# First attention ahead of the next preparation, no idle products, compact state, staggered VectorE operations

## The chip, the core and the metric

The kernel runs on one core of one Trainium2 chip. Its engines are TensorE (PE; its weight loads are PEld), VectorE (DVE), ScalarE (ACT), GpSimd (POOL) and SyncE (SP), which issues DMAs. The metric is the device time of one execution in microseconds (us), as a median over runs.

## The reference

Three layers follow one another. Shapes: batch 4, 8 heads, 768 steps, 48 channels per head; 3072 tokens of 384 values.

```python
# attention with a complex, decaying state per head (48 x 48), step by step
scale = np.minimum(mag, 0.999) / (mag + 1e-06)          # mag = |a_re + i a_im|
ar, ai = (a_re * scale)[t], (a_im * scale)[t]
S_re, S_im = ar * S_re - ai * S_im + outer(k[t], v[t]), ar * S_im + ai * S_re
y[t] = q[t] @ S_re
...
x = ((x @ w_a) * (x @ w_b)) @ w_out                     # dense layer, 384 -> 1536 -> 384
...
# tokens with x @ w_skip > 0 go to their best of 8 experts; the others pass unchanged
out = x + gate * (np.maximum(x @ w1[e], 0) @ w2[e])
```

## The kernel before, in words

The sequence of each batch is cut in two halves of three chunks of 128 steps. A half of a batch is a **slot**: eight slots, 0 to 7, in that order, `u = 2 * b + par`. Slots 0, 1, 6 and 7 are written out, slots 2 to 5 are a loop (`slots_of`, L170). Each engine has its own program for a slot, written by hand; engines meet in semaphores, and each runs its own list strictly in order.

Before a slot's attention its q and k are turned by the products of the gates over time. This **preparation** is a long chain on VectorE with squares, logarithms and exponentials on ScalarE between. It works on three **parts** (`PARTS`, 384 columns each): `squares` (L592), `magnitude` (L853), `root` (L604), `newton` (L859), `inverse` (L616), `scale` (L867), `scaled`, `first_gates`, `pair_products`, `pair_sums`, `next_pairs` (L905, three steps), `block_totals`, `carry`, `spread` (L932), `squares2` (L624), `norm` (L981), `inverse2` (L631) and `factors` (L986), whose last four instructions per part (L998 to L1003) write the turned k and q and count `k_made` and `q_made`. `link` (L835) is an instruction followed by a wait for its own end; `mark` has no wait. The preparation of slot u+1 runs during slot u, its first steps for u+2 (`ahead`) at the end of slot u. A fourth head pair lies in spare partitions of the three parts; SP moves it by DMA to columns of its own (`move_last_pair`, L236, four DMAs per part), counted in `moved`.

TensorE's slot (L480 to L528) is, per chunk j: `scores` (L383), two `turn_keys` (transposes, L406), `adds` (k times v, the chunk's addition to the state, L418), `values` (L433, scores times v, plus q times the carried state `zst`). ScalarE copies the transposed keys (L682) and, as `high_part` (L687), the result to fp32r; VectorE masks the scores (`masked`, L1108), adds the state (`added`, L1127 or L1129), turns it (`state`, L1144), writes `zst` (`state_out`, L1154) and computes `low_part` (L1115), the rest of the result, for which the next chunk's scores wait (`x_split`). The carried state has 112 partitions, head v of a pair in partitions from 64v; a value block of 32 channels that spans both heads (`mixed`) reads it over all 112, so the tile has zeros beside each head's own 48 columns.

The dense layer is threaded through the slots, twelve blocks of 128 hidden channels per slot: `up` (layer one, L339, nine products each for a and b), ScalarE's copies `gate` (L658), GpSimd's product (L1238), `down` (L366). Blocks 8 to 11 of a slot run beside the next slot's attention; slot 0 has only its own first eight, all after its attention. ScalarE's list puts `squares2` and `inverse2` of the next preparation and `squares` and `root` of the one after between the copies of these blocks (L737 to L762).

The start, 0 to 86 us: loads, the first preparation, the dense weights split in a high and a low half by TensorE and ScalarE, and `w_out` turned and multiplied with the gate weights (`turn_out`, `out_logits`, L573 to L578). In it TensorE also runs products whose results nobody reads: one `warm` (L563) after each of the twelve `out_logits`, and in slot 0 `warm` (L377) 10, 10 and 20 times after the first three pairs of the first scores, 3 after each `turn_keys` and 4 after each `values`. In slot 0 VectorE's order (L1158 on) mixes the attention's steps with the preparation of slot 1:

```python
                masked(0); prep("newton", 2); prep("scale", 0); added(0); state(0); low_part(0); state_out(0)
                prep("scale", 1); masked(1); prep("scale", 2); prep("scaled"); added(1); state(1); low_part(1); state_out(1)
                prep("first_gates"); prep("pair_products"); masked(2); prep("pair_sums"); added(2)
                prep("next_pairs", 1); prep("next_pairs", 2); low_part(2); prep("next_pairs", 3); ...
```

The experts follow after slot 8, which has only the last blocks of the dense layer.

Of the kernel before, what the change touches and what calls it, by code (L numbers as in the profile page):

```python
# [14 lines left out]
P = 128  # L15
# [86 lines left out]
def gated_attention(nc, s, con, lg, shared, slots, q_t, k_t, are_t, aim_t, v_t, w_a, w_b, w_out, w9, w1, w2, consts, token_ids, out):  # L102
# [5 lines left out]
    with ExitStack() as ctx:  # L108
# [17 lines left out]
        zst = sb("zst", [P, 2, PAIRS, 2 * D])  # L126
# [65 lines left out]
        def _(sp):  # L192
# [98 lines left out]
            def slot(b, par):  # L291
# [8 lines left out]
                if static and u == NU - 1:  # L300
                    sp.wait_ge(s["q_made"], 2 * GRP * NU)
                    sp.wait_ge(s["k_made"], 2 * GRP * NU)
                    sp.wait_ge(s["z_ready"], 2 * (2 * CU - 1) * B)
                    sp.dma_start(expert_w1(shared), w1[0].rearrange("(k p) f -> p k f", p=P)).then_inc(s["ld_w1"], 16)
# [21 lines left out]
        def _(pe):  # L326
            def slot(b, par):
# [55 lines left out]
                def scores(j):  # L383
# [7 lines left out]
                    for pr in range(PAIRS):  # L391
# [11 lines left out]
                        if j == 0 and pr < GRP:  # L403
                            warm((10, 10, 20)[pr])
# [13 lines left out]
                def adds(j):  # L418
# [3 lines left out]
                    if par == 1 or j > 0:  # L422
                        pe.wait_ge(s["z_ready"], 2 * (2 * CU - 1) * b + 2 * (CU * par + j))
                    for c in range(2):
                        for pr in range(PAIRS):
                            heads = vt[:, par, j, pr * LANES:(pr + 1) * LANES]
                            for v in range(2):
                                own = slice(HOFF * v, HOFF * v + D)
                                mm = pe.matmul(ps[own, UB + c, (2 * pr + v) * D:(2 * pr + v + 1) * D], ktn[:, c, pr, own], heads[:, own],
                                               start=True, stop=True, tile_position=(0, HOFF * v))  # L430
                    mm.then_inc(s["u_ready"], 1)

                def values(j):  # L433
# [19 lines left out]
                    if carried:  # L453
                        for x in range(3):
# [3 lines left out]
                            for c, t in enumerate((q, qi)):  # L458
                                for quad in range(4):
# [3 lines left out]
                                    mm = pe.matmul(block(n), zst[rows, c, pr, n % 3 * QUAD:(n % 3 + 1) * QUAD], lanes(t, pr, j, v), start=False,  # L463
# [99 lines left out]
            def warm(n):  # L563

                for i in range(n):
                    pe.matmul(ps[:, SC, 0:TG], wah[:, i % KC, 0:P], wah[:, i % KC, 0:TG], start=True, stop=True)

# [6 lines left out]
            for f in range(NF1):  # L574
# [3 lines left out]
                warm(1)  # L578
# [4 lines left out]
        def _(act):  # L583
# [40 lines left out]
            def squares2(w, par, i):  # L624

                x = PARTS[i]
                act.wait_ge(s["prodd"], GRP * w + i + 1)
# [11 lines left out]
            def slot(b, par):  # L639
# [64 lines left out]
                if has_att:  # L704
                    keys(0, 0)
                gate(0, 0)
                prep(inverse, 0)
                if has_att:
                    keys(0, 1)
                gate(0, 1)  # L710
                prep(inverse, 1)
                if has_att:
                    high_part(0)
                prep(inverse, 2)
                gate(1, 0)

                if has_att:
                    keys(1, 0)
                gate(1, 1)
                if has_att:  # L720
                    keys(1, 1)
                if has_att:
                    high_part(1)
                gate(2, 0)
                gate(2, 1)

                if has_att:
                    keys(2, 0)
                    keys(2, 1)
                gate(3, 0)  # L730
                if has_att:
                    high_part(2)
                gate(3, 1)
# [88 lines left out]
            for i in range(GRP):  # L822
                root(1, 1, i)
# [4 lines left out]
        def _(dve):  # L828
# [7 lines left out]
            def link(ins):  # L836

                mark(ins)
                dve.wait_ge(s["dv"], base[0] + count[0])

            def preparation(w, par):
# [16 lines left out]

                def newton(i):  # L859

                    x = PARTS[i]
                    dve.wait_ge(s["y0"], GRP * w + i + 1)
                    link(dve.scalar_tensor_tensor(g1[:, x], g1[:, x], -0.5, t0[:, x], ALU.mult, ALU.mult))
                    link(dve.scalar_tensor_tensor(t1[:, x], g1[:, x], 1.5, t1[:, x], ALU.add, ALU.mult))
                    dve.tensor_tensor(t0[:, x], t0[:, x], t1[:, x], ALU.mult).then_inc(s["mag"], 1)

                def scale(i):  # L867

                    x = PARTS[i]
                    dve.wait_ge(s["r0"], GRP * w + i + 1)  # L870
                    link(dve.scalar_tensor_tensor(t1[:, x], t0[:, x], 1e-6, g1[:, x], ALU.add, ALU.mult))
                    link(dve.scalar_tensor_tensor(t1[:, x], t1[:, x], 2.0, g1[:, x], ALU.subtract, ALU.mult))
                    link(dve.scalar_tensor_tensor(t1[:, x], t0[:, x], 0.999, t1[:, x], ALU.min, ALU.mult))
# [58 lines left out]
                def spread(part):  # L932
# [7 lines left out]
                    m = [[scratch(g2, 0), scratch(g2, 1)],  # L940
                         [scratch(g1, part), scratch(g0, part)]]
# [3 lines left out]
                    for x in range(2):  # L945
                        for c in range(2):
                            (link if x and c else mark)(dve.tensor_tensor(m[x][c], now[c], was[x], ALU.mult))
                    mark(dve.tensor_tensor(now[0], m[0][0], m[1][1], ALU.subtract))
                    link(dve.tensor_tensor(now[1], m[0][1], m[1][0], ALU.add))
                    dve.nop().then_inc(s["prodd"], 1)  # L950
# [35 lines left out]
                def factors(i):  # L986

                    x = PARTS[i]
                    dve.wait_ge(s["nr0"], GRP * w + i + 1)
                    dve.tensor_tensor(g2[:, x], g0[:, x], g1[:, x], ALU.mult).then_inc(s["re_free"], 1)  # L990
                    dve.wait_ge(s["re_free"], GRP * w + i + 1)
                    link(dve.scalar_tensor_tensor(g1[:, x], g2[:, x], 2.0, g1[:, x], ALU.subtract, ALU.mult))
# [4 lines left out]
                    link(dve.scalar_tensor_tensor(kh[:, :, 1], kh[:, :, 1], -1.0, rh[:, :, 1], ALU.mult, ALU.mult))  # L997
# [7 lines left out]
                def spreads():  # L1005
                    for part in range(GRP):
                        spread(part)
# [6 lines left out]
                return {"magnitude": magnitude, "newton": newton, "scale": scale, "scaled": scaled, "first_gates": first_gates,  # L1014
# [65 lines left out]
            def slot(b, par):  # L1080
# [38 lines left out]
                def added(j):  # L1119
# [3 lines left out]
                    for v in range(2):  # L1123
                        p = slice(HOFF * v, HOFF * v + D)
                        more = ps[p, UB:UB + 2, 0:DM].rearrange("p c (a e) -> p c a e", a=PAIRS)[:, :, :, v * D:(v + 1) * D]
                        if begins or ends:
                            dve.tensor_copy(wst[p], more).then_inc(s["u_added"], 1)  # L1127
                        else:
                            dve.tensor_tensor(wst[p], more, zst[p, :, :, v * D:(v + 1) * D], ALU.add)\  # L1129
                               .then_inc(s["u_added"], 1)  # L1130
# [16 lines left out]
                def state_out(j):  # L1147
# [555 lines left out]
```

## Time and profile before

| | us |
|---|---|
| median of 3 runs | 940.11 (939.25 to 947.06) |
| the profiled execution | 941.88 |
| its span, first to last instruction | 940.1 |
| TensorE, VectorE, ScalarE busy in the span | 869.5, 687.8, 367.9 |

The profile is of one execution, by the hardware's profiler. A row of the timeline is start, duration, engine, line of the kernel, operation, tile written and read, shape and count, and in brackets the idle time of the engine before it and what ended it. Matmuls are pipelined, so a row's duration is more than its share of the engine's time. The granted clock is a share of 2.4 GHz and has two levels, 1 and 0.5.

### The profile page before, as it was taken

To read this page: it belongs to the slowest core of one execution; us is meant where nothing else is said; L and a number is where in the kernel's file an instruction comes from. 1 tells how busy PE (TensorE), PEld (TensorE's weight loads), DVE (VectorE), ACT (ScalarE), POOL (GpSimd) and SP (SyncE) were. 2 spreads that over 40 slices of the span, in tenths; PEclk is the share of its full clock that TensorE was granted. 3 is DMA by queue.
4 is the path that set the end of the run, shared out by engine and by line. 5 is a ranking of instruction groups with operands and counts; after the bars stand their busy time and mean duration, and the time that the engine had idled before them with its cause. 6 is when DMAs were issued, how large, how long until landed. Compare 5 with 4: busy or idle time off the path is not lost. (4 is left out here: it accounts for less than half of the span.)

```text
span 940.1 us, 18542 instructions
## 1 busy us (share of the span) xinstructions
PE 869.5 (92%) x7046; PEld 735.7 (78%) x7046; DVE 687.8 (73%) x1421; ACT 367.9 (39%) x817; POOL 147.3 (16%) x144
## 2 busy tenths in 40 slices
PE   0898889999999999989989999999999984999997
PEld 0597678788877777878878778877878864999997
DVE  5975998899799879969997998999233005876761
ACT  5654125324523532443245245324222124554541
POOL 1000012011111210211111012111101651011011
PEclk9958999999999999999999999999999995999999
DMA  9928262073127205420821262011127424576540
GB/s 226 208 83 220 49 105 68 19 143 83 46 58 146 60 27 115 103 48 27 177 52 35 59 144 69 19 60 47 39 86 241 145 88 146 203 240 234 186 157 27
DMA packets 82592, 100.78 MB, mean 107 GB/s; under 512 B 33638, under 2 KB 75256, under 8 KB 82496
## 3 DMA queue, kind: packets, MB, share of 16 engines
q1 hardware_dynamic: 66256, 76.29, 31.5%
q10 hardware_dynamic: 13680, 18.68, 7.1%
q0 software_dynamic: 2560, 4.51, 1.3%
q8 instruction: 61, 1.00, 0.5%
q14 instruction: 35, 0.29, 0.1%
HBM read 82.32 MB, written 15.77 MB: 104 GB/s over the span
## 5 line engine op out<-in xcount | busy, mean ns | idle before, releaser
L366 PE MATMUL ps<-s_wo,s_gsb 128*128 128x393 f32 x576 | 205.8, 495 | 0.0
L1238 POOL TENSOR_TENSOR s_gsb<-s_asb,s_bsb 128x384 f32<-128x384 f32 x96 | 104.6, 1090 | 573.5 <-ACT s_bsb L658 573.5
L366 PEld LDWEIGHTS ps<-s_wo,s_gsb 128*128 128x128 f32 x576 | 106.2, 190 | 58.3 <-POOL s_gsb L1238 3.2
L350 PE MATMUL ps<-s_xh,s_wah 128*128 128x384 f32 x288 | 86.5, 409 | 13.1 <-ACT s_asb L658 9.4
L658 ACT COPY s_asb<-ps 128x384 f32<-128x384 f32 x96 | 45.6, 475 | 107.2 <-PE ps L350 106.2
L350 PEld LDWEIGHTS ps<-s_xh,s_wah 128*128 128x128 f32 x288 | 51.0, 190 | 35.4 <-ACT s_asb L658 14.0
L658 ACT COPY s_bsb<-ps 128x384 f32<-128x384 f32 x96 | 45.6, 475 | 64.6 <-PE ps L350 64.5
L350 PE MATMUL ps<-s_xh,s_wbh 128*128 128x384 f32 x288 | 68.5, 347 | 0.0
L350 PE MATMUL ps<-s_xh,s_wal 128*128 128x384 f32 x288 | 66.7, 340 | 0.0
L350 PE MATMUL ps<-s_xl,s_wah 128*128 128x384 f32 x288 | 66.5, 340 | 0.0
L350 PE MATMUL ps<-s_xl,s_wbh 128*128 128x384 f32 x288 | 66.3, 339 | 0.0
L1108 DVE TENSOR_TENSOR s_att<-ps,con 128x512 f32<-128x512 f32 x48 | 30.8, 683 | 48.4 <-PE ps L399 41.2
L350 PE MATMUL ps<-s_xh,s_wbl 128*128 128x384 f32 x288 | 65.8, 337 | 0.0
L682 ACT COPY s_ktn<-ps 128x448 f32<-128x448 f32 x48 | 25.5, 531 | 85.1 <-PE ps L413 85.1
L350 PEld LDWEIGHTS ps<-s_xh,s_wal 128*128 128x128 f32 x288 | 52.4, 191 | 0.0
L350 PEld LDWEIGHTS ps<-s_xl,s_wbh 128*128 128x128 f32 x288 | 52.2, 191 | 0.0
L350 PEld LDWEIGHTS ps<-s_xh,s_wbh 128*128 128x128 f32 x288 | 51.0, 191 | 1.4 <-issue 1.4
L350 PEld LDWEIGHTS ps<-s_xl,s_wah 128*128 128x128 f32 x288 | 51.8, 189 | 0.0
L350 PEld LDWEIGHTS ps<-s_xh,s_wbl 128*128 128x128 f32 x288 | 51.5, 189 | 0.0
L399 PE MATMUL ps<-s_qk 48*128 48x128 f32 x384 | 41.9, 295 | 8.1 <-DVE s_xl L1115 4.5
L1418 PE MATMUL eps<-e_w2h,e_hh 128*128 128x384 f32 x128 | 43.4, 339 | 0.0
L1418 PE MATMUL eps<-e_w2h,e_hl 128*128 128x384 f32 x128 | 42.8, 334 | 0.0
(236 smaller groups left out, 1815.7 us busy)
## 6 DMA issues: line engine op xcount, KB each, us to landing
s_wo<-in_w_out ACTq DMA_DIRECT2D x95, 192.0 KB, 2.4
s_tp<-in_w SPq DMA_DIRECT2D x8, 1536.0 KB, 7.1
s_gim<-in_w SPq DMA_DIRECT2D x8, 1536.0 KB, 6.9
s_vt<-in_v_t SPq DMA_DIRECT2D x16, 288.0 KB, 7.1
out_rows<-s_x SPq DMA_DIRECT2D x21, 192.0 KB, 3.8
s_gim<-in_aim_t SPq DMA_DIRECT2D x16, 216.0 KB, 3.2
s_gre<-in_are_t SPq DMA_DIRECT2D x16, 216.0 KB, 4.4
s_qk<-in_k_t SPq DMA_DIRECT2D x16, 216.0 KB, 3.9
```

Source lines behind the costliest of these rows:

```text
L350: mm = pe.matmul(ps[:, bank, 0:TG], w_[:, c, f * P:(f + 1) * P], x_[:, of, c], start=(i == 0), stop=(i == len(products) - 1))
L366: mm = pe.matmul(ps[:, DOWN + t, 0:ROW_OUT], gsb[:, n % 2, t * P:(t + 1) * P], wo[:, f % WO_BUFS], start=(f == 0), stop=(f == NF1 - 1))
L399: mm = pe.matmul(ps[:, SC + v, pr * CH:(pr + 1) * CH], lanes(kf, pr, j, v), lanes(qf, pr, j, v), start=(c == 0), stop=(c == 1))
L658: act.copy((asb, bsb)[x][:, n % 2], ps[:, (UP_A, UP_B)[x], 0:TG]).then_inc(s["ab_copied"], 1)
L682: act.copy(ktn[:, c].rearrange("p a l -> p (a l)"), ps[:, KT, 0:PAIRS * LANES])\
L1108: dve.tensor_tensor(att[:, v], ps[:, SC + v].rearrange("p (a t) -> p a t", a=PAIRS), mask, ALU.mult).then_inc(s["a_masked"], 1)
L1238: pool.tensor_tensor(gsb[:, x % 2], asb[:, x % 2], bsb[:, x % 2], ALU.mult).then_inc(s["g_ready"], 1)
L1418: mm = pe.matmul(ps[:, Y2 + t, 0:DM], h_[:, f, t * P:(t + 1) * P], w_[:, par, f], start=(f == 0 and i == 0), stop=(f == NF2 - 1 and i == 2))
```

## The change

It does five things. (1) In slot 0, VectorE does the attention's steps with little of the next preparation between, and the rest after `low_part(2)`; ScalarE takes two roots and the inverses of that preparation in between its attention steps. (2) The idle products after the `out_logits` and among the first scores go; those after `turn_keys` and `values` stay. (3) The state tile `zst` keeps 48 columns per pair with both heads above one another; a small tile `zmx` of 32 columns holds what mixed blocks read. `added` becomes one instruction, `state_out` three. (4) Dependent VectorE operations of different parts are interleaved, in place of waits: Newton steps and scales in the start, the spreads and the factors in every slot. The second part's spread takes scratch columns of another tile. (5) In the start ScalarE interleaves its copies of turned weights with `squares2`, `inverse2` and `squares` in another order.

```diff
-        zst = sb("zst", [P, 2, PAIRS, 2 * D])
+        zst = sb("zst", [P, 2, PAIRS, D])
+        zmx = sb("zmx", [P, 2, PAIRS, P // 4])
...
-                        if j == 0 and pr < GRP:
-                            warm((10, 10, 20)[pr])
...
-                        pe.wait_ge(s["z_ready"], 2 * (2 * CU - 1) * b + 2 * (CU * par + j))
+                        pe.wait_ge(s["z_ready"], 3 * (2 * CU - 1) * b + 3 * (CU * par + j))
...
-                                mm = pe.matmul(ps[own, UB + c, (2 * pr + v) * D:(2 * pr + v + 1) * D], ktn[:, c, pr, own], heads[:, own],
+                                keys_ = slice(0, HOFF) if v == 0 else own
+                                mm = pe.matmul(ps[keys_, UB + c, pr * D:(pr + 1) * D], ktn[:, c, pr, keys_], heads[:, own],
...
-                                    mm = pe.matmul(block(n), zst[rows, c, pr, n % 3 * QUAD:(n % 3 + 1) * QUAD], lanes(t, pr, j, v), start=False,
+                                    z = zmx[rows, c, pr] if v is None else zst[rows, c, pr, v * (D - QUAD):v * (D - QUAD) + QUAD]
+                                    mm = pe.matmul(block(n), z, lanes(t, pr, j, v), start=False,
...
-                warm(1)
...
+                def first_attention():
+
+                    for j in range(CU):
+                        keys(j, 0)
+                        keys(j, 1)
+                        for i in range(1, GRP):
+                            if j == 0:
+                                prep(root, i)
+                        if j == 1:
+                            prep(inverse, 0)
+                        high_part(j)
+                        for i in range(1, GRP):
+                            if j == 1:
+                                prep(inverse, i)
...
-            turned_out(0, 3)
+            turned_out(0, 1)
             squares2(0, 0, 0)
-            turned_out(3, 6)
+            turned_out(1, 3)
             squares2(0, 0, 1)
-            turned_out(6, 8)
+            turned_out(3, 5)
             squares2(0, 0, 2)
             for i in range(GRP):
+                turned_out(5 + i, 6 + i)
                 inverse2(0, 0, i)
-            turned_out(8, NF1)
-            for i in range(GRP):
+            turned_out(8, 10)
+            squares(1, 1, 0)
+            turned_out(10, NF1)
+            for i in range(1, GRP):
                 squares(1, 1, i)
...
-            for i in range(GRP):
-                root(1, 1, i)
+            root(1, 1, 0)
...
+                def newtons(parts):
+
+                    first_, second_ = {}, {}
+                    for i in parts:
+                        x = PARTS[i]
+                        dve.wait_ge(s["y0"], GRP * w + i + 1)
+                        first_[i] = marked(dve.scalar_tensor_tensor(g1[:, x], g1[:, x], -0.5, t0[:, x], ALU.mult, ALU.mult))
+                    for i in parts:
+                        x = PARTS[i]
+                        done(first_[i])
+                        second_[i] = marked(dve.scalar_tensor_tensor(t1[:, x], g1[:, x], 1.5, t1[:, x], ALU.add, ALU.mult))
+                    for i in parts:
+                        x = PARTS[i]
+                        done(second_[i])
+                        dve.tensor_tensor(t0[:, x], t0[:, x], t1[:, x], ALU.mult).then_inc(s["mag"], 1)
...
+                def spreads():
+
+                    first_ = spread_products(0)
+                    second_ = spread_products(1)
+                    spread_sums(0, first_)
+                    third_ = spread_products(2)
+                    spread_sums(1, second_)
+                    spread_sums(2, third_)
+                    dve.wait_ge(s["prodd"], 2 * (GRP * w + 2))
...
                 def last():
                     norm()
-                    for i in range(GRP):
-                        factors(i)
+                    phases(0)
+                    phases(1)
+                    inverse_0 = inverses(0)
+                    phases(2)
+                    inverse_1 = inverses(1)
+                    divided_0 = divided(0, inverse_0)
+                    inverse_2 = inverses(2)
+                    divided_1 = divided(1, inverse_1)
+                    turned(0, divided_0)
+                    divided_2 = divided(2, inverse_2)
+                    turned(1, divided_1)
+                    turned(2, divided_2)
...
+                    more = ps[L, UB:UB + 2, 0:PAIRS * D].rearrange("p c (a e) -> p c a e", a=PAIRS)
+                    if begins or ends:
+                        dve.tensor_copy(wst[L], more).then_inc(s["u_added"], 2)
+                    else:
+                        dve.tensor_tensor(wst[L], more, zst[L], ALU.add).then_inc(s["u_added"], 2)
...
+                    dve.tensor_tensor(zst[L], zm[L, 0], zm[L, 1], ALU.add).then_inc(s["z_ready"], 1)
                     for v in range(2):
                         p = slice(HOFF * v, HOFF * v + D)
-                        dve.tensor_tensor(zst[p, :, :, v * D:(v + 1) * D], zm[p, 0], zm[p, 1], ALU.add)\
+                        part_, half_ = (slice(QUAD, D), slice(0, D - QUAD)) if v == 0 else (slice(0, D - QUAD), slice(D - QUAD, QUAD))
+                        dve.tensor_tensor(zmx[p, :, :, half_], zm[p, 0, :, :, part_], zm[p, 1, :, :, part_], ALU.add)\
                            .then_inc(s["z_ready"], 1)
...
+                if static and u == 0:
+                    masked(0)
+                    prep("newton", 0)
+                    added(0)
+                    state(0)
+                    low_part(0)
+                    state_out(0)
+                    prep("newtons", (1, 2))
+                    masked(1)
+                    prep("scale", 0)
+                    added(1)
+                    state(1)
+                    low_part(1)
+                    state_out(1)
+                    prep("scale", 1)
+                    masked(2)
+                    prep("scale", 2)
+                    added(2)
+                    low_part(2)
+                    prep("scaled")
+                    prep("first_gates")
+                    prep("pair_products")
+                    prep("pair_sums")
...
-            for i in range(GRP):
-                first["newton"](i)
-            for i in range(GRP):
-                first["scale"](i)
+            first["newtons"]((0, 1, 2))
+            first["scales"]((0, 1, 2))
```

`scales` is batched like `newtons`. `phases`, `inverses`, `divided` and `turned` are the pieces of `factors` for one part (L990; L992; L996 and L997; L998 to L1003). `spread_products` are a part's four products, `spread_sums` its two sums, each of which now counts `prodd`. All other slots keep VectorE's order but for `ahead("newtons", (0, 1))`.

## Rows read from the trace of the kernel before

**Rows 1.** Stretches: us, busy PE, PEld, DVE, ACT, POOL, granted clock, DMA share, GB/s.
```profile
49.00:74.00 25.00, 24.73 (x113) 24.40 (x115) 16.90 (x37) 13.23 (x32) 0.26 (x1) 0.50 0.23 55
74.00:86.00 12.00, 12.00 (x66) 10.49 (x66) 3.26 (x6) 4.13 (x9) 0.00 (x0) 0.77 1.03 205
86.00:120.00 34.00, 25.14 (x416) 19.90 (x417) 32.19 (x63) 7.64 (x15) 0.00 (x0) 0.95 0.44 123
...
300.00:320.00 20.00, 17.45 (x76) 14.57 (x75) 18.82 (x38) 9.60 (x25) 4.44 (x4) 0.91 0.22 59
```
**Rows 2.** Waits of TensorE, 160 to 780 us: for whom, us, times, longest.
```profile
PE ps L350 <- ACT s_asb L658: 7.5, 3, 2.6
```
**Rows 3.** Timeline of all engines in slot 2, around a wait.
```profile
306.21 0.52 ACT L635 ACTIVATE s_gim<-s_gre 128x384 f32<-128x384 f32 x1 [2.37 <-DVE s_gre L984]
...
307.19 0.46 ACT L658 COPY s_asb<-ps 128x384 f32<-128x384 f32 x1
...
307.71 0.85 PE L350 MATMUL ps<-s_xh,s_wah 128*128 128x384 f32 x3 [2.55 <-ACT s_asb L658]
```
**Rows 4.** Timeline of TensorE in the first slot.
```profile
85.82 0.49 PE L399 MATMUL ps<-s_qk 48*128 48x128 f32 x4
...
94.25 0.49 PE L399 MATMUL ps<-s_qk 48*128 48x128 f32 x4 [2.21 <-DVE s_xl L1115]
...
105.74 0.49 PE L399 MATMUL ps<-s_qk 48*128 48x128 f32 x4 [2.32 <-DVE s_xl L1115]
...
119.67 0.80 PE L350 MATMUL ps<-s_xh,s_wah 128*128 128x384 f32 x3 [3.48 <-DVE s_xl L1115]
```
**Rows 5.** Timeline of VectorE in the start.
```profile
14.11 0.56 DVE L864 SCALAR_TENSOR_TENSOR s_tp<-s_gim,s_tp 128x384 f32<-128x384 f32 x1
...
14.70 0.56 DVE L865 TENSOR_TENSOR s_tp<-s_tp 128x384 f32<-128x384 f32 x1
...
15.18 0.55 DVE L863 SCALAR_TENSOR_TENSOR s_gim<-s_gim,s_tp 128x384 f32<-128x384 f32 x1
```
**Rows 6.** Groups of VectorE by form: count, busy us, mean ns, idle before.
```profile
L1129 DVE TENSOR_TENSOR s_wst<-ps,s_zst 48x384 f32<-48x384 f32 x32 | 17.8, 555 | 11.5 <-PE ps L429 10.4
...
L1145 DVE TENSOR_TENSOR s_tp<-s_wst,s_gg 112x192 f32<-112x192 f32 x40 | 14.0, 351 | 0.0
```
**Rows 7.** Timeline of VectorE, second and third part's spread in slot 2.
```profile
297.04 1.22 DVE L947 TENSOR_TENSOR s_gim<-s_tp 128x294 f32<-128x294 f32 x3
...
299.65 1.22 DVE L947 TENSOR_TENSOR s_gim<-s_tp 128x294 f32<-128x294 f32 x3
```
**Rows 8.** Timeline of slot 3: a copy, and TensorE's use of its bank.
```profile
384.62 0.46 ACT L658 COPY s_asb<-ps 128x384 f32<-128x384 f32 x1
...
386.39 0.98 PE L350 MATMUL ps<-s_xh,s_wah 128*128 128x384 f32 x3
```
**Rows 9.** Timeline of the start: ScalarE's third root, VectorE's scaling and third pair step.
```profile
16.01 0.52 ACT L614 ACTIVATE s_gim<-s_tp 128x384 f32<-128x384 f32 x1
...
23.81 1.36 DVE L876 SCALAR_TENSOR_TENSOR s_gre<-s_gre,s_tp 128x1152 f32<-128x1152 f32 x1
...
36.47 0.76 DVE L911 TENSOR_TENSOR s_gim<-s_tp,s_gre 128x576 f32<-128x576 f32 x1
```
**Rows 10.** Timeline of VectorE: third norm, last q, third pair step of slot 0.
```profile
58.28 0.56 DVE L984 TENSOR_TENSOR s_gre<-s_gre,s_gim 128x384 f32<-128x384 f32 x1 [3.71 <-ACT s_gim L629]
...
69.94 0.55 DVE L1003 TENSOR_TENSOR s_qk<-s_qk,s_tp 128x384 f32<-128x384 f32 x1
...
119.53 0.76 DVE L911 TENSOR_TENSOR s_gim<-s_tp,s_gre 128x576 f32<-128x576 f32 x1
```
**Rows 11.** SP's moves of the last pair (L227): ns min, median, max; time to landing.
```profile
L227 SPq DMA_DIRECT2D s_qk<-s_qk x48: 584/594/742, 63.1 to 660.5; - x48
...
DMA to landing us min/median/max: 2.1/2.2/3.5
```
**Rows 12.** Timeline of TensorE: the last idle products among the first scores.
```profile
82.14 3.75 PE L381 MATMUL ps<-s_wah 128*128 128x384 f32 x20
```

More of the change, by code:

```diff
@@ new lines, in attention @@
+                def attention():
+                    if has_att:
+                        keys(0, 0)
+                    gate(0, 0)
+                    prep(inverse, 0)
+                    if has_att:
+                        keys(0, 1)
+                    gate(0, 1)
+                    prep(inverse, 1)
+                    if has_att:
+                        high_part(0)
+                    prep(inverse, 2)
+                    gate(1, 0)
+                    if has_att:
+                        keys(1, 0)
+                    gate(1, 1)
+                    if has_att:
+                        keys(1, 1)
+                    if has_att:
+                        high_part(1)
+                    gate(2, 0)
+                    gate(2, 1)
+                    if has_att:
+                        keys(2, 0)
+                        keys(2, 1)
+                    gate(3, 0)
+                    if has_att:
+                        high_part(2)
+                    gate(3, 1)
@@ new lines, in newton, with scales @@
+                def newton(i):
+                    newtons((i,))
+                def scales(parts):
+                    first_, second_ = {}, {}
+                    for i in parts:
+                        x = PARTS[i]
+                        dve.wait_ge(s["r0"], GRP * w + i + 1)
+                        first_[i] = marked(dve.scalar_tensor_tensor(t1[:, x], t0[:, x], 1e-6, g1[:, x], ALU.add, ALU.mult))
+                    for i in parts:
+                        x = PARTS[i]
+                        done(first_[i])
+                        second_[i] = marked(dve.scalar_tensor_tensor(t1[:, x], t1[:, x], 2.0, g1[:, x], ALU.subtract, ALU.mult))
+                    for i in parts:
+                        x = PARTS[i]
+                        done(second_[i])
+                        mark(dve.scalar_tensor_tensor(t1[:, x], t0[:, x], 0.999, t1[:, x], ALU.min, ALU.mult))
+                    done(count[0])
@@ L944, in spread, with spread_products, spread_sums @@
                     was = [t5[:, c, rows_, :-1, n:n + 1].to_broadcast([P, gr, k_, n]) for c in range(2)]
-                    for x in range(2):
+                    return m, now, was
+                def spread_products(part):
+                    m, now, was = spread_of(part)
+                    for x in (1, 0):
                         for c in range(2):
[L947 to L950, printed above, removed]
+                            if part == 2 and x == 0 and c == 1:
+                                dve.wait_ge(s["prodd"], 2 * (GRP * w + 1))
+                            mark(dve.tensor_tensor(m[x][c], now[c], was[x], ALU.mult))
+                    return count[0]
+                def spread_sums(part, products):
+                    m, now, _ = spread_of(part)
+                    done(products)
+                    dve.tensor_tensor(now[0], m[0][0], m[1][1], ALU.subtract).then_inc(s["prodd"], 1)
+                    dve.tensor_tensor(now[1], m[0][1], m[1][0], ALU.add).then_inc(s["prodd"], 1)
+                def spreads():
[6 more added lines that the diff above has]
+                    dve.wait_ge(s["prodd"], 2 * (GRP * w + 2))
                 def carry():
@@ L1122, in added @@
                     begins, ends = par == 0 and j == 0, par == 1 and j == CU - 1
[L1123 to L1130, printed above, removed]
+                    more = ps[L, UB:UB + 2, 0:PAIRS * D].rearrange("p c (a e) -> p c a e", a=PAIRS)
+                    if begins or ends:
+                        dve.tensor_copy(wst[L], more).then_inc(s["u_added"], 2)
+                    else:
+                        dve.tensor_tensor(wst[L], more, zst[L], ALU.add).then_inc(s["u_added"], 2)
                 def state(j):
@@ L1178, in slot @@
                 prep("next_pairs", 1)
                 prep("next_pairs", 2)
-                low_part(2)
+                if not (static and u == 0):
+                    low_part(2)
                 prep("next_pairs", 3)
@@ L1212, in _ @@
             second["magnitude"]()
-            for i in range(2):
-                second["newton"](i)
             dve.wait_ge(s["ld_const"], 16)
```

133 lines of the change are left out of this document (54 added, 79 removed).

## The prediction

> **What bounds the kernel now.** I read the table of stretches first. From 49 to 74 us TensorE is busy nearly throughout, yet at half its clock; from 86 to 120, the first slot's attention, it is busy 25 of 34 us while VectorE is busy 32 [rows 1]. That stretch is bound by VectorE and by the handing to and fro. Then the waits of TensorE from 160 to 780 us: for another engine's work inside the slots it waits in three places that matter, 7.5 us in all, each time for ScalarE's copy of a layer-one product out of PSUM [rows 2]. So the middle is bound by TensorE, and an edit on VectorE is worth there what it takes from those waits. The timeline around one of them (slot 2) shows the cause: ScalarE's queue stands at the logarithm L635 until VectorE's norm (L984) is there, the copy L658 stands behind it, and TensorE starts 2.55 us late [rows 3]. Slots 2, 4 and 6 have this wait; in odd slots no third state update stands ahead of the norm. Last, TensorE's rows of the first slot: the first chunk's last scores start at 85.82, the next chunks' at 94.25 and 105.74, layer one at 119.67, the last three after 2.2, 2.3 and 3.5 us of idle time that VectorE's L1115 ended [rows 4].
>
> **The later slots.** A VectorE instruction that waits for the one before it starts 0.59 us after it, one that need not wait 0.48 (L864 to L865; L865 to the next L863) [rows 5]: 0.11 for the wait. The Trainium skill ("VectorE: DVE Perf Modes", The DRAIN you can't avoid) says that a semaphore between two such operations costs nothing extra; the trace differs here, and by that rule the staggering would save nothing, which rival 2 prices.
> - Added state: two instructions of 48 partitions, 555 ns each, become one of 112 partitions with the same 384 columns. The nearest row of 112 partitions has 192 columns and takes 351 ns [rows 6], so columns set the time. I take 0.56 saved; bounds 0 (the time doubles with the partitions) and 0.6.
> - State out: two such become one and two small ones of 48x128: 0.48, 0.2 and 0.28 is 0.95 against 1.14, so 0.2 saved; bounds 0.35 lost (each small one as long as the 351 ns row) and 0.3 saved. The adds now wait for three writes in place of two, the last of them 0.2 earlier.
> - Spreads: a part takes 2.61 us, from its first product to the next part's [rows 7]. Six instructions without waits at 0.375 (three products take 1.22, start to start somewhat less each) are 2.25: three times 0.35, and 0.2 for the link after the last part, 1.25. Bounds 0 and 1.5.
>
> Ahead of the norm lie 0.56 (the third chunk's alone: before the earlier ones VectorE waits for TensorE), 0.2 and 1.25: 2.0 earlier, which leaves 0.5 of the stall. Three slots: 6.0. Behind slot 2's stall the granted clock shows 0.91 over 300 to 320 [rows 1]: 3.6 of the 20 us at 1.2 GHz in place of 2.4, half of their work lost. I take 1.7 of it as saved (bounds 0 and 1.8).
>
> What is late next: in the staggered order a first part is handed over later though the last comes earlier. The first part's sums stand behind the second's products, 4 x 0.375 = 1.5 later, less the 0.56. ScalarE's copy behind them ends at 385.08 in slot 3 and TensorE takes the bank at 386.39 [rows 8]: a margin of 1.3 that holds. The next copy has less, I estimate 0.3 lost in slots 1, 3 and 5 (0.9). The first k and q follow two more phases, two inverses and a division, some 3.5 us, and each phase waits for an inverse of ScalarE that stands between two copies; ScalarE's squares for the next slot but one wait for them. Walked with the same durations this is 0.7 each in slots 2 and 4 (1.4). Sum: 6.0 + 1.7 - 0.9 - 1.4 = 5.4 us gained (between -2 and 9). TensorE's own work there stays, but for 64 weight columns in place of 48 in half of the state products: nothing, as their moving columns stay (at most 1 us over all slots).
>
> **The start.** The first preparation's Newton steps now go line by line over all three parts, so the last first line waits for ScalarE's third root, which ends at 16.53 [rows 9]. The remaining six at 0.48 end at 20.0; the first result leaves at 19.0 instead of 15.3 (14.70 plus 0.56). ScalarE's inverses follow, two activations of 0.52 each, and the scales, batched likewise, end at 25.8: L876 starts 2.0 later than its 23.81, and ScalarE's weight copies behind the inverses are as late, and with them the loads into the stages that they empty. Against this ScalarE's new order lets the squares pass copies of turned weights: the norm that waited 3.7 us and began at 58.28 [rows 10] waits no more, and the k and q that end at 70.5 (69.94 plus 0.55) end at 69.5. With four moves at 0.6 on SP's queue and 2.2 to landing [rows 11] the last pair's scores can start at 74.1.
>
> Before, the 40 idle products among the first scores held TensorE to 85.82; the last 20 alone take 3.75 us at the risen clock [rows 12]. Their removal is worth 11.7 us at this point, the moves being late next. That of the 12 between the logits is hidden behind VectorE's chain.
>
> The chunks. The first takes 9.0 where it took 8.4 (85.82 to 94.25): ScalarE runs two roots, six activations, 3.1 us, ahead of its high part, and I add 1.5 for a clock that is at half when it begins; 1.1 of idle goes. The second takes 11.0 where it took 11.5: of its idle 2.3 all but the copy and the subtraction (1.1) goes, but two Newton steps stand ahead of its mask. The third takes 9.4 where it took 13.9: 2.4 of idle, some 0.9 of a late mask and 1.5 of low clock go (0.95 over 86 to 120 is 3.4 us at half [rows 1]). Together 29.4 for 33.9; layer one starts at 103.5, 16.2 earlier. If all waits fit it is 27.5, at half clock throughout 40.
>
> But VectorE has only put work off. At 119.53, as it begins the third pair step (L911) [rows 10], it had done the next preparation's scaling, first gates, pair sums and two pair steps. The same work without a break runs from 23.81 to 36.47 [rows 9]: 12.7 us. It now starts at 103.5, so the third step begins at 116.2, 3.3 earlier; with 1.25 from spreads and state out the norm is 4.5 earlier. ScalarE's queue waits for it as in rows 3, and TensorE, which runs out of free banks some 13 us before, takes up its work at half clock: 0.8 lost. The start brings 3.7 us (between -8 and 7). Its attention issues no DMA; ScalarE's roots and inverses pass only copies, and SP's loads for slot 2 come earlier, with nobody waiting.
>
> **Sum.** 5.4 + 3.7 = 9.1 us. The profiled execution took 941.88 us (span 940.1 and 1.8 around it): 932.8. The median of the three runs shown is 1.8 below it, so I predict 931.0 for the median.
>
> **Rivals.**
> 1. The clock stays at half through the first attention. From 49 to 74 it stayed there with TensorE busy, and it rose among the idle products (0.77 over 74 to 86) [rows 1], which go. Against it: the scores stream too. Price: 40 in place of 29.4 for the chunks, about 11 us: 942.0. The Trainium skill ("TensorE: Matmul & The Clock Gate", What's actually happening) says that the low rate is the default and activity releases it; the rise in 74 to 86 agrees, and the two cases differ only in whether the scores are enough.
> 2. The wait between dependent operations costs nothing extra (the skill's rule above). The norm is then 0.75 earlier: 2.2 in three slots, no 1.7, hand-backs 2.3 as before, the start 2.7: 2.6 gained, 937.5. Rows 5 speak against it.
> 3. All fits: no hand-backs (2.3), the rests of the stall gone (1.5), and in the start the chunks at 27.5 and no cold restart (2.3): 6.1 more, 924.9. For it: TensorE has margin in most slots.
> 4. Slower: late first parts. If their lag of 0.9 to 3.5 us passes the margin [rows 8] by 2.5 us in each of the seven slots that prepare, ScalarE's queue holds back the copies and TensorE each time: 17.5 lost against the 3.7 of the start, 953.9. It decides from a lag of 1.3 us. For it: ScalarE's queue does stand like that in rows 3. Against: k and q have later consumers than the spread.
>
> **How the numbers follow.** Forecast 0.42, rival 3 0.24, rival 1 0.16, rival 2 0.10, rival 4 0.08. The range goes from 922, a little beyond rival 3, to 943, beyond rival 1; rival 4 and the tails are left out. One per cent, about what a measurement of this kernel tells from no change, is 9.4 us. Below 930.7 lie rival 3 and about half of the forecast's own spread: 0.45; above 949.5 rival 4: 0.08; between, 0.47.
>
> **What would show it.** After the change: TensorE's waits of rows 2 near 2 us, the first chunk's last scores near 74, layer one near 103.5, then a long wait of TensorE for ScalarE behind the spreads, and the second slot's scores 3.7 earlier. It is wrong if layer one starts after 110 (rival 1) or new waits for L658 stand in odd slots (rival 4).

## The result: 1.4% slower, and the profile after

The changed kernel takes 947.32 us (median of 4 runs, 945.9 to 948.74), the kernel before beside it 939.68 (4 runs, 934.31 to 947.06): a ratio of 1.0141, 95% interval 1.0086 to 1.0195. The ratios in this document are estimated from the fast executions of both kernels and are not the quotients of the medians (this one would be 1.0081). The forecast was 931.0 with a range of 922 to 943. The profiled execution took 947.21 us, its span is 945.4.

First the waits of TensorE from 160 to 780 us in the kernel after (who waits for whom, us in total, times, longest). The last line shown is what is left of the wait of [rows 2].

```profile
PE ps L367 <- POOL s_gsb L1352: 11.4, 5, 3.5
...
PE ps L351 <- ACT s_asb L653: 1.7, 3, 0.6
```

The wait that the change was to shorten did shrink: three waits of 0.5 to 0.6 us for ScalarE's copy, 1.7 us in place of 7.5. New is a wait of layer two (L367) for GpSimd's product (L1352), 3.5 us in each of slots 1, 3 and 5 and 0.5 twice; the kernel before has none for GpSimd in this stretch. Where it falls shows in the starts of the slots (a slot's first scores, from TensorE's timeline), and in the time from each to the next:

| | slot 1 starts | 1 | 2 | 3 | 4 | 5 | 6 | slot 7 starts |
|---|---|---|---|---|---|---|---|---|
| before | 162.43 | 82.70 | 84.78 | 84.38 | 87.10 | 82.74 | 83.12 | 667.25 |
| after | 158.10 | 88.31 | 82.64 | 88.77 | 82.67 | 88.32 | 81.84 | 670.65 |

Against this one execution of the kernel before the start gained 4.3 us. Slots 2, 4 and 6 gained 7.9 together. Slots 1, 3 and 5 lost 15.6. These lines of the kernel after, of the timelines of GpSimd, VectorE and TensorE at the end of slot 1 (start, duration, engine, line, operation, count, and in brackets the idle time before and what ended it), show how:

```profile
224.27 0.55 DVE L1084 TENSOR_TENSOR s_gim<-s_qk,s_tp 128x384 f32<-128x384 f32 x1
...
224.38 9.19 POOL L1352 TENSOR_TENSOR s_gsb<-s_asb,s_bsb 128x384 f32<-128x384 f32 x2 [2.93 <-ACT s_bsb L653]
...
224.74 0.55 DVE L1085 TENSOR_TENSOR s_gim<-s_qk,s_tp 128x384 f32<-128x384 f32 x1
...
229.97 0.55 DVE L1089 TENSOR_TENSOR s_qk<-s_qk,s_tp 128x384 f32<-128x384 f32 x1
230.44 2.28 DVE L884 SCALAR_TENSOR_TENSOR s_tp<-s_tp 128x384 f32<-128x384 f32 x3
...
232.36 3.36 PE L367 MATMUL ps<-s_wo,s_gsb 128*128 128x393 f32 x6 [3.47 <-POOL s_gsb L1352]
```

GpSimd begins at 224.38 a product that takes 1.02 us when it is alone. VectorE is then in the last steps: fourteen instructions from 224.27 and the first two of L884 behind them, each starting 0.47 or less after the one before, none waiting. The third of L884 is the first to start later (231.51, which is 0.60 after the second); it takes 1.20 us where the others take 0.55, and GpSimd's product ends at 232.30, after 7.92 us. TensorE, which needs it, stands 3.47 us. Its clock falls after the stop: over 232 to 238 the granted clock (columns as in [rows 1]) is 0.72, which is 3.4 us at 1.2 GHz in place of 2.4.

```profile
232.00:238.00 6.00, 5.64 (x17) 4.17 (x18) 0.72 (x1) 0.09 (x1) 1.57 (x2) 0.72 0.23 41
```

In the kernel before, at the same place, GpSimd gets in at once. The rows are from the timelines of GpSimd and VectorE of the kernel before. L997 ends a link, so VectorE waits for it, and L998 after that wait is the instruction that is lengthened:

```profile
234.63 0.35 DVE L997 SCALAR_TENSOR_TENSOR s_qk<-s_qk,s_gim 128x192 f32<-128x192 f32 x1
...
234.67 1.18 POOL L1238 TENSOR_TENSOR s_gsb<-s_asb,s_bsb 128x384 f32<-128x384 f32 x1 [5.08 <-ACT s_bsb L658]
...
235.01 1.26 DVE L998 TENSOR_TENSOR s_gim<-s_qk,s_tp 128x384 f32<-128x384 f32 x1
```

The Trainium skill ("SBUF — State Buffer", SBUF: two separate sides) says that VectorE and GpSimd share a pair of ports as an exclusive lock, taken for a whole instruction. The traces agree in that an instruction of the one is lengthened while the other works (L998 here takes 1.26 us, 0.56 for the part before), and show more: GpSimd's product was held up not for one instruction of VectorE but for the whole run of them.

A second thing is slower: the state products. Half of them now load 64 weight columns. These are the groups of TensorE by form, kernel after (count, busy us, mean ns); in a timeline the 32 of a chunk take 1.13 us, and 0.93 before.

```profile
L429 PE MATMUL ps<-s_vt,s_ktn 128*64 128x48 f32 x384 | 27.9, 227 | 1.7 <-ACT s_ktn L677 1.1
L429 PE MATMUL ps<-s_vt,s_ktn 128*48 128x48 f32 x384 | 25.2, 220 | 0.0
```

In the first slot, the rows that answer to [rows 4] (timeline of TensorE, kernel after):

```profile
73.26 0.80 PE L400 MATMUL ps<-s_qk 48*128 48x128 f32 x4 [2.24 <-DMA s_gim<-s_gim]
...
82.47 0.49 PE L400 MATMUL ps<-s_qk 48*128 48x128 f32 x4 [0.57 <-DVE s_xl L1207]
...
92.92 0.49 PE L400 MATMUL ps<-s_qk 48*128 48x128 f32 x4 [0.36 <-DVE s_xl L1207]
...
102.66 0.79 PE L351 MATMUL ps<-s_xh,s_wah 128*128 128x384 f32 x3 [0.29 <-DVE s_xl L1207]
130.06 1.33 PE L351 MATMUL ps<-s_xh,s_wah 128*128 128x384 f32 x3 [13.80 <-ACT s_asb L653]
```

The last pair's first scores wait for SP's moves, the waits in front of the next chunks and of layer one are 0.3 to 0.6 us (2.2 to 3.5 before), layer one starts 17 us earlier, and then TensorE stands 13.8 us.

### The profile page after: what moved, and what is told of

Same layout as the page of the kernel before. It is cut to its first block and busy times, and to the rows that moved or that the text cites. A ratio compares the mean times of both kernels' runs of the same rounds, so it can differ in the third digit from the quotient of the medians.

```text
span 945.4 us, 18426 instructions
## 1 busy us (share of the span) xinstructions
PE 857.9 (91%) x6994; PEld 722.2 (76%) x6994; DVE 648.7 (69%) x1418; ACT 368.0 (39%) x817; POOL 172.3 (18%) x144
## 5 line engine op out<-in xcount | busy, mean ns | idle before, releaser
L1352 POOL TENSOR_TENSOR s_gsb<-s_asb,s_bsb 128x384 f32<-128x384 f32 x96 | 129.6, 1351 | 558.5 <-ACT s_bsb L653 558.5
L367 PE MATMUL ps<-s_wo,s_gsb 128*128 128x393 f32 x576 | 210.1, 504 | 11.5 <-POOL s_gsb L1352 11.4
L367 PEld LDWEIGHTS ps<-s_wo,s_gsb 128*128 128x128 f32 x576 | 107.7, 192 | 72.3 <-POOL s_gsb L1352 15.8
L351 PE MATMUL ps<-s_xh,s_wah 128*128 128x384 f32 x288 | 88.6, 417 | 15.8 <-ACT s_asb L653 15.5
L682 ACT CAST s_xh<-ps 128x384 fp32r<-128x384 f32 x24 | 11.5, 481 | 82.7 <-PE ps L464 81.1
```

Of the source, the lines that this page charges most:

```text
L351: mm = pe.matmul(ps[:, bank, 0:TG], w_[:, c, f * P:(f + 1) * P], x_[:, of, c], start=(i == 0), stop=(i == len(products) - 1))
L367: mm = pe.matmul(ps[:, DOWN + t, 0:ROW_OUT], gsb[:, n % 2, t * P:(t + 1) * P], wo[:, f % WO_BUFS], start=(f == 0), stop=(f == NF1 - 1))
L682: act.copy(xh[:, par, :, j * CH:(j + 1) * CH], ps[:, XT, 0:DM].rearrange("p (k t) -> p k t", k=KC)).then_inc(s["xt_copied"], 1)
L1352: pool.tensor_tensor(gsb[:, x % 2], asb[:, x % 2], bsb[:, x % 2], ALU.mult).then_inc(s["g_ready"], 1)
```

## The experiments

Theory A: VectorE's unbroken run keeps GpSimd out. Theory B: a state product costs by its weight columns. Their rivals are in the expectations. The first four runs test them from both sides: each effect is taken out of the changed kernel, and put into the kernel before. A ratio is to the kernel before, run beside it.

**two_waits** (the changed kernel):

```diff
                     turned(0, divided_0)
+                    dve.wait_ge(s["q_made"], 2 * GRP * w + 2)
                     divided_2 = divided(2, inverse_2)
                     turned(1, divided_1)
+                    dve.wait_ge(s["q_made"], 2 * GRP * w + 4)
                     turned(2, divided_2)
```

> The changed kernel, and VectorE waits twice in each slot's last steps for its own last instruction (after the four rotation products of the first part and of the second). Theory A (VectorE's unbroken run of instructions keeps GpSimd's product out until it ends or waits): GpSimd's products of 8 us in slots 1, 3 and 5 become about 3 to 4 us, TensorE's waits of 3.5 us for them go (to 0.5 or less), and the half clock behind them too; each is worth 3.5 + 1.7, so 947 becomes about 932. Rival (the hold-up is the order of the steps, first parts handed over late, and the product is only where it shows): VectorE is 0.2 us later per slot, the waits stay, 947 to 949.

929.01 us (928.17 to 930.39), 0.9868 of before (0.9817 to 0.992): 18.3 less than the changed kernel, for two waits a slot. Timelines of GpSimd and VectorE in this run, same place:

```profile
223.38 2.72 POOL L1354 TENSOR_TENSOR s_gsb<-s_asb,s_bsb 128x384 f32<-128x384 f32 x1 [2.94 <-ACT s_bsb L653]
...
224.68 0.54 DVE L1089 TENSOR_TENSOR s_qk<-s_qk,s_tp 128x384 f32<-128x384 f32 x1
225.25 1.07 DVE L1077 SCALAR_TENSOR_TENSOR s_qk<-s_qk,s_gim 128x192 f32<-128x192 f32 x1
```

VectorE's wait stands between 224.68 and 225.25 (0.57 from start to start in place of 0.47), and there the product gets through: the instruction behind the wait takes 1.07 in place of 0.34, and the product ends after 2.72. No wait for GpSimd is left in TensorE's list from 160 to 780 us; slots 1, 3 and 5 take 82.93, 83.06 and 82.91. Theory A holds, and the rival, by which two more waits could only cost, falls.

**before_staggered_last** (the kernel before, with the last steps alone in the changed order):

```diff
 def last():
     norm()
-    for i in range(GRP):
-        factors(i)
+    phases(0)
+    phases(1)
+    inverse_0 = inverses(0)
...
+    turned(1, divided_1)
+    turned(2, divided_2)
```

> The kernel before with nothing changed but the order of VectorE's last steps of a preparation (phases, inverses, divisions and rotations staggered over the three parts as in the changed kernel). Theory A (VectorE's unbroken run keeps GpSimd out): products of GpSimd of 6 to 8 us appear at the ends of the slots where one is due then, with waits of TensorE for them of about 3.5 us and half clock behind: 3 to 15 us slower, 943 to 955. Rival (the staggering by itself is harmless or a gain, and the loss is elsewhere): products at most 1.6 us, 938 to 940.

947.76 us (10 runs, 939.29 to 958.06), ratio 1.007 (1.0016 to 1.0124). Its waits of TensorE from 160 to 780 us, and GpSimd's timeline in slot 2:

```profile
PE ps L366 <- POOL s_gsb L1270: 10.2, 6, 3.2
PE ps L350 <- ACT s_asb L658: 7.4, 3, 2.6
```

```profile
306.65 8.94 POOL L1270 TENSOR_TENSOR s_gsb<-s_asb,s_bsb 128x384 f32<-128x384 f32 x2 [3.17 <-ACT s_bsb L658]
```

The reordering alone makes the new wait, while the wait of [rows 2] stays. Here it falls into slots 2, 4 and 6, which take 89.97, 90.75 and 87.24 (84.78, 87.10 and 83.12 before). So which slots lose seems to depend on where a product is due while the run lasts; that was not tested by itself.

**adds48** (the changed kernel; rows 48 to 63 of the state's sums then hold old values) and **before_adds64** (the kernel before):

```diff
-keys_ = slice(0, HOFF) if v == 0 else own
-mm = pe.matmul(ps[keys_, UB + c, ...], ktn[:, c, pr, keys_], heads[:, own],
+mm = pe.matmul(ps[own, UB + c, ...], ktn[:, c, pr, own], heads[:, own],
```

The second is the same edit the other way round.

> The changed kernel with 48 weight columns again in the first heads' state products (rows 48 to 63 of the sums then hold old values, which no output reads). Theory B (a state product costs by its weight columns): the 32 products of a chunk take 0.93 us again where they take 1.13, start to start 0.21 less, 24 chunks, 5 us: 942. Rival (what got slower is that both halves now write the same columns of the bank, or the compact layout): the group stays at 1.13 us and the time at 947.

> The kernel before with 64 weight columns in the first heads' state products, and nothing else. Theory B (the cost is in the weight columns): the 32 products of a chunk take 1.13 us in place of 0.93; 24 chunks by 0.21 are 5 us: the kernel before plus 5, about 945. Rival (the cost is in the new layout of the sums): 0.93 us and no change, 940.

adds48: 943.86 us (938.65 to 952.98), ratio 1.0059 (1.0008 to 1.011), some 3.5 under the changed kernel. before_adds64: 938.44 (935.2 to 945.83), ratio 1.0007 (0.9963 to 1.0051), where theory B expected about 945: the time misses it, and by itself it doesn't decide, as executions of the kernel before differ among themselves by more than 5 us. The traces do. One chunk's products in TensorE's timeline, adds48 and then before_adds64:

```profile
163.42 0.93 PE L428 MATMUL ps<-s_vt,s_ktn 128*48 128x48 f32 x32
164.27 1.12 PE L450 MATMUL ps<-s_att,s_vt 128*32 128x128 f32 x32
```

```profile
171.54 1.13 PE L430 MATMUL ps<-s_vt,s_ktn 128*64 128x48 f32 x32
172.60 1.12 PE L452 MATMUL ps<-s_att,s_vt 128*32 128x128 f32 x32
```

0.85 from start to start with 48 weight columns, 1.06 with 64. The kernel before (0.85) and the kernel after (1.06) have the same figures with the layouts the other way round: the width costs 0.21 a chunk, and the layout nothing. From slot 1's scores to slot 7's before_adds64 takes 509.24 us, the kernel before 504.82. The Trainium skill ("TensorE: Matmul & The Clock Gate", LDWEIGHTS (loading the stationary operand)) says that a load's time goes by its columns, at 1.2 columns a ns. By that 16 loads of 16 more columns are an estimated 0.21 us, and the trace agrees in the difference; the 40 ns that the same rule gives for a load of 48 columns (an estimate too) do not fit 32 of them in 0.85 us.

**both**: the edits of two_waits and adds48 together.

> The changed kernel with the two waits of the run two_waits and the 48 weight columns of the run adds48. Theories A and B, each shown in the trace of its own run, add up: 929 less 5 is 924. Rival (TensorE's time saved in the products turns into waits for VectorE or ScalarE, as nothing else is earlier): the products at 0.93 us, but new waits of TensorE in every slot, 928 to 930.

924.43 us (6 runs, 924.12 to 928.02), ratio 0.9886 (0.9842 to 0.9931): 4.6 under two_waits, where 24 chunks by 0.21 are 5.0. Slots 1 to 6 take 82.30, 81.43, 82.44, 81.45, 82.30 and 81.23.

**by_parts48**: the changed kernel with 48 columns, and the last steps part by part.

```diff
-                    phases(0)
-                    phases(1)
...
-                    turned(2, divided_2)
+                    for i in range(GRP):
+                        phases(i)
+                        divided_ = divided(i, inverses(i))
+                        turned(i, divided_)
```

> The changed kernel with 48 weight columns, and VectorE's last steps part by part again as in the kernel before, each linked step waiting for the one before it. Theory A (the loss is GpSimd kept out, and any wait lets it in): products of GpSimd at most 1.6 us, no waits of TensorE for them, 924 to 926, as in the run both. Rival (the staggering brings its own gain of some 0.5 to 1 us a slot by an earlier end of the last steps): 928 to 930.

923.23 us (921.43 to 924.26), ratio 0.9859 (0.9802 to 0.9916), within 1.2 us of both. So no gain of staggering these steps shows even where GpSimd gets in.

**idle_back_scores**: the run both with the 40 idle products among the first scores.

```diff
+                        if j == 0 and pr < GRP:
+                            warm((10, 10, 20)[pr])
```

> The run both with the 40 idle products among the first scores as in the kernel before. By the working of the prediction their removal brought the scores 11.7 us forward where the logits run at half clock, and a part of it the rest of the start. If that holds: slot 1's scores 2 to 8 us later than in the run both, 926 to 932. Rival (VectorE's chain behind the first attention sets the start, and the products only fill time): slot 1's scores within 1 us, 924.

932.76 us (10 runs, 929.82 to 936.44), ratio 0.9991 (0.9958 to 1.0024). The last of the first scores start at 82.02 (72.92 in both), slot 1's at 164.14 (157.08). Of these 7.1 us the idle products account for some 5.0 to 7.1: the first scores, ahead of them, already start 2.1 later (69.85 for 67.72), with the granted clock over 50 to 55 us at 0.50 (0.92 in both). Slot 4 is longer too, 85.39 for 81.45, with a gap of TensorE at its start that both doesn't have. Timeline of TensorE in this run ("issue" is time in which it waited for nothing that the profile shows):

```profile
413.24 0.38 PE L400 MATMUL ps<-s_gim 48*128 48x128 f32 x2 [1.84 <-issue]
```

This gap is in the kernel before as well, and in the kernel after hardly any is left (0.38 us).

**first_order_back**: the run both with the first slot's order as before, and no idle products.

```diff
-                if static and u == 0:
-                    first_attention()
-                else:
-                    attention()
+                attention()
...
+            second["newtons"]((0, 1))
...
-                if static and u == 0:
-                    masked(0)
-                    prep("newton", 0)
...
```

> The run both, with the first slot's order as in the kernel before (the next preparation mixed into the first attention on VectorE and ScalarE, three roots ahead of it) but without the idle products. Theory C (the start of the changed kernel brings nothing: the profiled execution of the kernel before happened to run its logits at half clock, and its executions of 932 us did not; put-off work of VectorE comes back as TensorE's wait of 13.8 us): slot 1's scores at about 151 in place of 157, 917 to 919. Rival (the new order is a gain of 4 as the profiled execution of before showed it): slot 1's scores at 160 to 162, 928.

917.79 us (6 runs, 914.26 to 919.81), ratio 0.9799 (0.9752 to 0.9845). Timeline of TensorE:

```profile
84.08 0.49 PE L400 MATMUL ps<-s_qk 48*128 48x128 f32 x4 [2.78 <-DVE s_xl L1206]
96.28 0.49 PE L400 MATMUL ps<-s_qk 48*128 48x128 f32 x4 [0.37 <-DVE s_xl L1206]
...
109.51 1.33 PE L351 MATMUL ps<-s_xh,s_wah 128*128 128x384 f32 x3 [3.68 <-DVE s_xl L1206]
```

Layer one starts at 109.51 in place of 102.27 (both), but the wait of 13.8 does not come: slot 1's scores start at 151.47, 5.6 us before those of both. The first attention's new order is a loss. This run is faster than the kernel before and the kernel after.

**logit_idle_back** (that, with the 12 idle products between the logits again) and **best_by_parts** (first_order_back, the last steps part by part):

> The run first_order_back with the 12 idle products between the logits as in the kernel before. Rival D (their removal was not free: they decide whether the logits run at full clock, as in the executions of the kernel before near 932 us): the logits from 50 to 70 us at full clock in most executions, the first scores earlier, 914 or less. By the prediction's term they cost and bring nothing: 918, with the same spread of 914 to 920.

> The run first_order_back with VectorE's last steps part by part as in the kernel before, in place of the staggered order with two waits. By theory A the two orders are worth the same, as each lets GpSimd in: 916 to 918. Rival (the staggering has a gain of its own of half a microsecond a slot): 921 to 922.

logit_idle_back: 915.69 us (913.63 to 921.38), ratio 0.9778 (0.9722 to 0.9834); five of six runs are at 916.1 or less, in first_order_back two of six. Its profile shows the clock at full over 55 to 60 us, where that of first_order_back is at half. But the spreads overlap, so whether these products help is not settled. best_by_parts: 917.52 (913.78 to 919.11), ratio 0.9781 (0.9726 to 0.9835), the same as first_order_back: theory A again.

## Why the prediction was wrong, step by step

- **"An edit on VectorE is worth there what it takes from those waits": the step that failed.** The prediction asked of the staggered last steps only when each part is handed over. It did not ask what VectorE's short waits gave to another engine. They let GpSimd in: without them TensorE waited 11.4 us for its product, and with the half clock behind each stop (about 1.7 us) the loss was 18.3 us by two_waits. Rival 4 had the sign but not the mechanism: no new wait for ScalarE's copies stands in slots 1, 3 and 5. Neither of the two signs of being wrong that the prediction named came; the wait that did come was not among its rivals.
- **"64 weight columns … nothing (at most 1 us over all slots)": mis-sized.** The reason given was that the moving columns stay; the width of the weights alone measured 0.21 a chunk, 4.6 us in all.
- **The shorter stall: right.** 0.5 of it was to be left; 0.52 to 0.62 is. One instruction of 112 by 384 in place of two of 48 takes 558 ns, as assumed from [rows 6]:

```profile
L1219 DVE TENSOR_TENSOR s_wst<-ps,s_zst 112x384 f32<-112x384 f32 x16 | 8.9, 558 | 14.1 <-PE ps L429 12.9 <-DVE s_gim L930 0.4
```

- **The later slots' 5.4: too small without the two losses.** From slot 1's scores to slot 7's, both takes 491.15 us and the kernel before 504.82: 13.7. The stalls and their clock are the 7.7 that the working had; the hand-backs of 2.3 were not seen; and of the 6.0 left some 5 were in no step. The list of waits that gave [rows 2] has 3.6 us in two more, marked "issue", which the prediction passed over. They lie where slot 4 begins, the loop's second turn (timeline of TensorE, kernel before), and the granted clock behind them is 0.63 over 418 to 422, some 1.5 us lost:

```profile
414.29 0.46 PE L399 MATMUL ps<-s_qk 48*128 48x128 f32 x3 [1.53 <-issue]
...
416.81 0.27 PE L399 MATMUL ps<-s_qk 48*128 48x128 f32 x1 [2.06 <-issue]
```

  Such gaps, one of 1.8 us or more each, are seen in the four kernels profiled here that have the 40 idle products, and in none of the other eight (0.4 or less), though the products run 300 us earlier. The cause is open.
- **The start: way-points right, base wrong.** Predicted were the last pair's scores at 74.1, layer one at 103.5, then a wait of some 13 us, and 3.7 gained; measured were 73.26, 102.66, 13.8 and 4.3. Some of this agreement is luck: the three chunks took 9.2, 10.5 and 9.7 for 9.0, 11.0 and 9.4, and the terms named for the first (8.4, 3.1 of ScalarE, 1.5 of clock, less 1.1) do not add up to its 9.0. The idle products, put at 11.7 at the last first scores, cost 7.0 to 9.1 there (idle_back_scores). And the base was one execution. Of the 25 runs of the kernel before beside two_waits, 13 took 930.9 to 936.3 at a mean clock of 0.968 to 0.974, and 12 took 939.6 to 944.6 at 0.960 to 0.965. The profiled execution ran its logits at half clock [rows 1], that of the kernel after most of them at full (1.00 over 50 to 60), so the 4.3 holds for this pair only. That of before_adds64, whose start differs only in the weight columns, took 935.27 us, and its stretch

```profile
50.00:55.00 5.00, 5.00 (x46) 5.00 (x46) 4.39 (x11) 4.01 (x11) 0.00 (x0) 1.00 0.01 2
```

  shows most of them at full clock; slot 1's scores start at 151.03 there, 7 us before those of the changed kernel. Against such an execution the start loses. Two parts of the change work against each other in it: removing the idle products gained 5.0 to 7.1 us (idle_back_scores), and putting the preparation behind the attention gives 5.6 to 6.6 back (first_order_back, by slot 1's start and by the median), where the prediction had both in its sum, as 3.7 gained in all; "VectorE has only put work off" was right, but what it costs was put too low. With the old order and no idle products (first_order_back) slot 1's scores start 11 us before those of the kernel before's profiled execution.
- **The 12 products between the logits, "hidden":** open, as said with logit_idle_back.
- **Rivals 1 and 2.** The granted clock rose during the first chunk without the idle products (0.53 over 75 to 80, 1.00 over 80 to 85), so rival 1 fell. Rival 2's rule of no cost for a wait is not what [rows 5] show, but its consequence, that staggering the last steps saves nothing, came true (by_parts48); a likely reason, not tested, is that TensorE doesn't wait for their end.

The sum as put, with the two losses, is 931.0 + 18.3 + 4.6 = 953.9; the later slots' extra 8.3 gives 945.6, against 947.3 measured. The rest, 1.7, is within the spread of the runs; the sum is put together after the fact and tests nothing.

## What to carry to other kernels

Before removing waits from one engine, list what the engines that share a path with it do in the same stretch: here two short waits put back into VectorE's run were worth 18 us, because they are where GpSimd gets in. A wider weight block for the sake of one instruction less on another engine was paid here on TensorE in every one of those small products. And take the base of a start-up from more than one execution: two groups of executions of the same kernel, at different mean granted clocks, lay 9 us apart here, about what the change was to bring.

## What was not expected of the hardware

- A product of GpSimd that takes 1.02 us alone took 7.92 us beside back-to-back VectorE instructions with two inputs (kernel after), and 2.72 us once VectorE had one wait of 0.1 us in it (two_waits).
- The width of a weight block showed in products of only 48 columns: 0.21 us for 16 blocks of 64 in place of 48.
- With the 40 idle products in the first slot TensorE has a gap of 1.8 us or more where slot 4 begins, without them 0.4 or less.
- The kernel before has two clusters of times some 9 us apart, with the mean granted clock of the execution telling which (0.968 and more, 0.965 and less).
